# The first gated turn at slot 32 in place of 34, with the value weights split in that turn

## What was changed

The first gated turn begins at slot 32 in place of 34, and all later turns, with the pairs placed by them, come two slots earlier; pairs 4 and 5 stay at slots 28 and 38. The mixes of the last channel tile go from slots 34 and 36 to slot 32. The splits of the eight value-weight tiles go from slots 26 to 36 to slots 35 to 42.

```diff
-GATE_AT = 34
-FIRST_PAIRS, TURN_PAIRS = [0, 7, 14, 21], [-6, 4]
-PAIR_AT = FIRST_PAIRS + [GATE_AT + turn * TURN_SLOTS + at for turn in range(STEPS - 2) for at in TURN_PAIRS]
+GATE_AT = 32
+FIRST_PAIRS, TURN_PAIRS = [0, 7, 14, 21, 28, 38], [-6, 4]
+PAIR_AT = FIRST_PAIRS + [GATE_AT + turn * TURN_SLOTS + at for turn in range(1, STEPS - 2) for at in TURN_PAIRS]
...
-FIRST_MIX = [10, 16, 19, 19, 24, 26, 34, 36]
+FIRST_MIX = [10, 16, 19, 19, 24, 26, 32, 32]
...
-SPLIT_SLOTS = [8, 11, 15, 17, 18, 23, 24, 25, 26, 29, 30, 31, 32, 34, 35, 36]
+SPLIT_SLOTS = [8, 11, 15, 17, 18, 23, 24, 25, 35, 36, 37, 38, 39, 40, 41, 42]
```

## What the kernel has to compute

```python
scores = scale * np.matmul(q, k.transpose(0, 1, 3, 2))
cum = np.cumsum(np.maximum(s, 0.0), axis=-1)
bias = -(cum[:, :, :, None] - cum[:, :, None, :])
scores = np.where(causal, -1000000000.0, scores + np.minimum(bias, 0.0))
attn = np.exp(scores - np.max(scores, axis=-1, keepdims=True))
attn = attn / (np.sum(attn, axis=-1, keepdims=True) + 1e-09)
x = np.matmul(attn, v)                       # heads side by side: (B, S, 512)
...
xk = mu_k * x + (1.0 - mu_k) * x_prev        # the gated layer; x_prev: one row back
xr = mu_r * x + (1.0 - mu_r) * x_prev
k = np.maximum(xk @ w_k, 0.0)                # 512 -> 1024, the hidden groups
v = k * k @ w_v                              # 1024 -> 512, the value groups
x = 1.0 / (1.0 + np.exp(-(xr @ w_r))) * v
...
h = np.maximum(x.transpose(0, 2, 1) @ w_tok1, 0.0) @ w_tok2    # the mixer layer
u = x + h.transpose(0, 2, 1)
out = u + np.maximum(u @ w_ch1, 0.0) @ w_ch2
```

## Baseline

| | before |
|---|---|
| median of the runs | 921.35 us |
| the profiled execution's own time, and its span | 919.9 us, 917.9 us |
| TensorE busy | 874.0 us, 95% of the span |
| VectorE, ScalarE, GpSimd busy | 506.4, 378.8, 397.7 us |
| mean granted TensorE clock | 0.988 |
| TensorE in the chain that ended last | 75% |

### One profiled run, no edit

The page is one execution under the profiler, slowest core; times in us unless marked ns, Lnnn a source line. Parts: engine busy times, 40 slices in busy tenths (PEclk is TensorE's granted clock), DMA queues, the critical chain, the costliest instruction groups (busy, mean ns, idle before and its releaser), DMA issues.

```text
span 917.9 us, 16480 instructions
## 1 busy us (share of the span) xinstructions
PE 874.0 (95%) x5797; PEld 769.5 (84%) x5797; DVE 506.4 (55%) x1193; ACT 378.8 (41%) x950; POOL 397.7 (43%) x684
## 2 busy tenths in 40 slices
PE   5877789999999999999999999999999999999998
PEld 4766578998889988998899997888888888888898
DVE  3566657878868788777866754124322522342232
ACT  2567656566665575656734442111111112111111
POOL 4378986766867769677655606300000000000000
PEclk9999889999999999999999999999999999999999
DMA  4652212141231310413013114100110020010010
GB/s 103 196 157 65 66 40 54 33 97 40 60 84 27 92 52 27 101 38 86 1 61 140 46 58 158 52 0 1 46 52 1 24 75 1 1 47 1 1 46 24
DMA packets 79968, 51.74 MB, mean 56 GB/s; under 512 B 60240, under 2 KB 69072, under 8 KB 79888
## 3 DMA queue, kind: packets, MB, share of 16 engines
q1 hardware_dynamic: 79888, 50.70, 18.9%
HBM read 41.17 MB, written 9.51 MB: 55 GB/s over the span
## 4 chain that ended last, share of the span: by engine, by line
PE 75%; issue 8%; POOL 7%; DVE 4%; ACT 3%; DMA 1%; SPq 1%; DVEq 0%; POOLq 0%; ACTq 0%
PE psum L174 58%; PE psum L783 5%; PE psum L739 4%; PE psum L754 3%; POOL sq L662 2%; POOL v_hl L584 2%; ACT z L971 2%; PE psum L720 2%; DVE p_t L1175 1%; POOL z L598 1%; PE psum L764 1%; POOL k_lo L666 1%; PE psum L850 1%; DVE z L1157 1%; PE psum L875 1%
## 5 line engine op out<-in xcount | busy, mean ns | idle before, releaser
L1315 DVE SCALAR_TENSOR_TENSOR hid_lo<-psum,hid_hi 128x512 fp32r<-128x512 f32 (+1 forms) x60 | 38.3, 638 | 154.5 <-ACT hid_hi L1082 154.5
L1082 ACT ACTIVATE hid_hi<-psum 128x512 fp32r<-128x512 f32 (+1 forms) x60 | 33.4, 557 | 201.3 <-PE psum L174 201.3
L598 POOL TENSOR_SCALAR z<-cum_k,cum_qp 128x128 f32<-128x128 f32 (+4 forms) x160 | 92.9, 589 | 39.8 <-DMA cum_k<-cum_scratch 32.5
L971 ACT ACTIVATE z<-z,z_min 128x128 f32<-128x128 f32 (+4 forms) x160 | 95.4, 598 | 35.7 <-DVE z_min L1157 35.4
L174 PE MATMUL psum<-u_hi,c_hi 128*128 128x512 f32 (+1 forms) x240 | 90.3, 376 | 0.0
L174 PE MATMUL psum<-hid_hi,c_hi 128*128 128x512 f32 (+1 forms) x240 | 90.0, 375 | 0.0
L174 PE MATMUL psum<-hid_hi,c_lo 128*128 128x512 f32 (+1 forms) x240 | 88.6, 369 | 0.0
L174 PE MATMUL psum<-u_hi,c_lo 128*128 128x512 f32 (+1 forms) x240 | 88.6, 369 | 0.0
L174 PE MATMUL psum<-hid_lo,c_hi 128*128 128x512 f32 (+1 forms) x240 | 88.6, 369 | 0.0
L174 PE MATMUL psum<-u_lo,c_hi 128*128 128x512 f32 (+1 forms) x240 | 88.5, 369 | 0.0
L1157 DVE CUSTOM_DVE_ANT_0 z<-psum,z 128x128 f32<-128x128 f32 (+4 forms) x160 | 70.7, 478 | 24.8 <-PE psum L739 17.0
(11 more groups left out here) (131 smaller groups left out, 2170.1 us busy)
## 6 DMA issues: line engine op xcount, KB each, us to landing
cum_k<-cum_scratch SPq DMA_DIRECT2D x32, 288.0 KB, 3.7
q_raw<-in_q SPq DMA_DIRECT2D x32, 144.0 KB, 2.7
k_raw<-in_k SPq DMA_DIRECT2D x32, 144.0 KB, 3.0
mixed_scratch<-gate SPq DMA_DIRECT2D x32, 144.0 KB, 1.7
x_t<-mixed_scratch SPq DMA_DIRECT2D x8, 576.0 KB, 4.5
out<-o_sb SPq DMA_DIRECT2D x18, 256.0 KB, 2.0
v_raw<-in_v SPq DMA_DIRECT2D x32, 128.0 KB, 2.4
c_raw<-in_moe_w_ch SPq DMA_DIRECT2D x4, 768.0 KB, 6.5
```

The source lines that it names most:

```text
L598: done = nc.gpsimd.tensor_scalar(z_view(h, i), cum_k[0:r, h, 0:n], -1.0, cum_qp[0:r, i, h:h + 1], ALU.mult, ALU.add)
L971: nc.scalar.activation(w, w, ACT.Exp, bias=z_min[0:SIZE[i], h, i:i + 1], scale=-1.0, accum_out=z_sum[0:SIZE[i], p % 2, i, h:h + 1]).then_i ...
L1082: nc.scalar.activation(hid[f % 3][0][:, 0, 0:WIDTH[j]], s_bank[f % 2][:, 0:WIDTH[j]], ACT.Relu)\
L1315: nc.vector.scalar_tensor_tensor(lo, s_bank[f % 2][:, 0:WIDTH[j]], 0.0, hi.bitcast(F32), ALU.max, ALU.subtract).then_inc(hid_lo, 1)
```

## Measured

Slower: a run takes 1.6% more time than it did.

The changed kernel takes 934.93 us (median of four runs, 933.14 to 936.94), the kernel before 920.89 us (median of four runs, 920.1 to 922.37). The ratio is 1.0158, with a 95% interval of 1.0137 to 1.0178: the change makes the kernel 14 us slower.

A forecast was written before the change was run, and what follows sets the result against it. GpSimd's in-order queue was taken to bound the time before about 140 us, TensorE after it. Up to 8 us saved, less 2 to 4 us of new TensorE waits, net about 5 us, gave 916.5 us, range 911.5 to 921.5.

The forecast's parts named there:

- the splits in GpSimd's queue, ahead of the last mix's low part: Before the third gated slot: TensorE idles 2.77 us for xm_lo, which GpSimd makes only after value-weight splits of 1.27 us each.
- The saving of up to 8 us: Before the hidden groups: fillers 1.2 us, the xm_lo wait 2.8, low clock about 3, smaller waits perhaps 1.
- the fillers of two slots: Before the gated turn: two slots dropped, whose TensorE filler took about 0.6 us each, saving 1.2 us.
- the waits, put at 2.8 and 1 us: Before the hidden groups: TensorE's wait for xm_lo, 2.8 us, and smaller waits, perhaps 1 us, would be saved.
- the clock, put at 3 us: In 130 to 140 us: TensorE busy 9.11 us at mean granted clock 0.66, read as about 3 us lost.
- what is saved there reaches the end: After about 140 us TensorE is busy nearly all the time, so time saved before it should reach the end.
- the give-back: Beside the hidden groups: eight splits, 10.2 us, fall on GpSimd with 11.9 us free; 2 to 4 us new TensorE waits.
- The way to the other side: Hidden groups: GpSimd falls behind, TensorE stands, its clock falls; 11 us lost, about 924 us; slower by over 0.3%: 0.12.
- no gated work runs up to about 140 us: Up to about 140 us the first pairs' attention runs without gated work, and TensorE is not the limit there.

## Looking back

### Why the prediction was wrong

The prediction was 916.5 us: up to 8 us saved ahead of the hidden groups, 2 to 4 us given back beside them. The kernel took 934.93 us.

The main cause of the slower kernel is GpSimd's work, and its in-order queue, beside the hidden groups of the first turn. With the change, the biases of pair 5 and seven of the value-weight splits stand behind the first hidden square (GpSimd's square of a hidden group's result, which the value groups need): from the first hidden to the first value group GpSimd has 28.0 us of work, where it had 12.8 us, and the stretch takes 39.0 us in place of 22.7 us, 16.3 us more. With pair 5's biases alone issued two slots earlier the changed kernel took 925.61 us in place of 934.93 us and the stretch 29.8 us; with the splits alone put back to their old slots it took 926.55 us and the stretch 32.7 us. The two removals are worth 9.2 and 6.3 us of the stretch, each by itself. They need not add: about 2.7 us of the 16.3 us, on balance, is TensorE work that only moved into the stretch, which neither removes, and the two together were not run. For the biases it is their place in the queue that costs, since the same biases ran ahead of the square in idle time; for the splits only their presence in the stretch is shown to cost, since with each split issued ahead of the square of its slot the stretch stayed at 39.0 us.

Point by point:

- That the splits in GpSimd's queue, ahead of the last mix's low part, bound the time before the hidden groups: right for one wait, wrong for the stretch. TensorE's 2.77 us wait for that low part is gone, and the granted clock in 130 to 140 us is 1.00, where it was 0.66. But another wait of 2.03 us, for VectorE's scaling of the attention output, is there in its place, and in 110 to 120 us the clock is now 0.83, where it was 1.00. In the whole lead, from pair 4's first transposes to the first hidden group, TensorE is idle for 5.1 us, before for 5.3 us. With the splits alone put back a wait of 2.63 us for the low part was there again, and the lead took 31.5 us, against 30.9 us with the splits moved.
- The saving of up to 8 us: the lead is 7.1 us shorter, but that this is near 8 us is luck. About 3.5 us of it is work that only moved behind the first hidden product, 2.5 us for pair 4's last 23 matmuls and 1.0 us for the transposes of pair 5's q and k. The 3.6 us left over are less than half of the 8 us; the fillers of two slots are gone, as forecast (1.2 us), but the waits, put at 2.8 and 1 us, gave 0.3 us on balance, and the clock, put at 3 us, rose over the lead only from 0.87 to 0.91.
- That what is saved there reaches the end: wrong. From the first value group to the end the kernel takes 4.2 us longer; every run with pairs 4 and 5 at their new place against the turn has 2.5 to 4.8 us of this, and the run with the splits alone moved has none. TensorE's busy time in it is 2.5 us longer, with ten transposes of pair 5 more and a clock of 0.83 in 180 to 190 us, and its idle time 1.7 us longer; what each of these makes was not taken apart.
- The step that failed is the give-back: 2 to 4 us of new TensorE waits were estimated. The stretch grew by 16.3 us: 8.6 us of new idle time of TensorE, and 7.7 us of busy time, 2.7 us of which are the work that moved in and the rest goes with the lower clock, 0.87 in place of 1.00. The estimate set the 10.2 us of the splits against 11.9 us of free GpSimd time in 140 to 170 us, but that free time belonged to the old order, in which four of pair 5's five biases were done before the first square, by 141.4 us. The change keeps pair 5 at its slot and moves the turn two slots up, so 6.1 us of biases come into the same stretch: 15.2 us more work where 11.9 us were free, and 7.3 us of idle time just ahead of it that an in-order queue could not use. The prediction named these biases in half a sentence and gave them no price.
- The way to the other side, GpSimd falling behind in the hidden groups with TensorE standing and its clock falling, is what happened; the chance given to it was 0.12 and its time 924 us, 11 us too short. TensorE waits there for 2.2, 2.6 and 3.3 us at a time, and the granted clock in the four windows from 150 to 190 us is 0.81 to 0.84, means that lie between its two levels of 1.2 and 2.4 GHz, where it was 1.00 before.
- That no gated work runs up to about 140 us is a misreading of small weight: in the kernel before TensorE's first gated product starts at 122.79 us.

The sum of the stretches closes: 7.1 us less from pair 4's first transposes to the first hidden group, 16.3 us more from there to the first value group, 4.2 us more from there to the end, and 1.8 us more up to pair 4, where the change takes only one split away and where kernels that are the same up to there differ by up to 3.4 us. With rounding that is 15.2 us between the spans, and 14.0 us between the medians.

The rival cause, that ScalarE's copy of pair 4's last outputs (which waits for TensorE work behind the first hidden group) holds back the first ReLU, is real but small: with that copy alone moved one slot later the first square came 3.2 us sooner behind the first hidden product and the kernel took 931.46 us, the stretch 37.2 us. The splits alone, moved in the kernel before, cost 6.6 us in the stretch and gave back 4.0 us earlier, 1.0 us of it up to pair 4, within the variation there: 922.42 us. Whether the change would gain with both the splits put back and the biases moved was not run.

### What to carry to other kernels

When a stage is moved against another, list for every in-order engine what now stands behind the first operation that waits for the moved stage, and price all of it: work that used to fill idle time ahead of that operation becomes load behind it. Free time of an engine in a profile belongs to the order in which it was measured, so compare new work with it only after everything that moves has been moved on paper. A wait removed upstream is worth no more than what the next queue downstream can take.

### What the runs showed of the hardware

VectorE's subtraction k_lo, which reads two operands from SBUF, takes 0.45 us with GpSimd idle, and up to 3.37 us beside GpSimd's splits. VectorE's timeline of the kernel before, at a time when GpSimd has nothing to do from 155.10 to 156.22 us:

```profile
155.15 0.45 DVE L1236 TENSOR_TENSOR k_lo<-sq,k_hi 128x288 fp32r<-128x288 f32 x1
```

VectorE's timeline of the changed kernel:

```profile
158.82 1.50 DVE L1236 TENSOR_TENSOR k_lo<-sq,k_hi 128x288 fp32r<-128x288 f32 x1 [4.04 <-POOL sq L662]
...
163.84 3.37 DVE L1236 TENSOR_TENSOR k_lo<-sq,k_hi 128x288 fp32r<-128x288 f32 x1 [2.03 <-POOL sq L662]
```

GpSimd's timeline of the same kernel at these times:

```profile
158.75 1.26 POOL L681 TENSOR_TENSOR wv_lo<-wv_raw,wv_hi 128x512 fp32r<-128x512 f32 x1
...
163.78 1.27 POOL L681 TENSOR_TENSOR wv_lo<-wv_raw,wv_hi 128x512 fp32r<-128x512 f32 x1
165.01 0.66 POOL L662 TENSOR_TENSOR sq<-rel 128x288 f32<-128x288 f32 x1
165.64 1.26 POOL L681 TENSOR_TENSOR wv_lo<-wv_raw,wv_hi 128x512 fp32r<-128x512 f32 x1
167.36 0.67 POOL L662 TENSOR_TENSOR sq<-rel 128x288 f32<-128x288 f32 x1 [0.46 <-DVE k_lo L1236]
```

The first k_lo starts 0.07 us behind a split and ends 0.31 us after it; the second ends 0.31 us after the last of three GpSimd operations in a row, and only then can GpSimd's next square, which waits for it, begin. The run with ScalarE's copy moved has the same: 3.37 us, ending 0.31 us after the last of three. With the splits put back the first k_lo took 0.46 us, although GpSimd had begun a pair of biases 0.05 us ahead of it, as VectorE's and GpSimd's timelines of that kernel show.

```profile
154.96 0.46 DVE L1236 TENSOR_TENSOR k_lo<-sq,k_hi 128x288 fp32r<-128x288 f32 x1 [2.81 <-POOL sq L662]
```

```profile
154.91 1.77 POOL L598 TENSOR_SCALAR z<-cum_k,cum_qp 64x576 f32<-64x576 f32 x2
```

So a part of what the splits cost is likely this: the 3.37 us one is on the chain of waits and ahead of a TensorE wait of 3.30 us. How much of the splits' 6.3 us it makes was not measured by itself. The Trainium skill, "SBUF — State Buffer", section "Who interferes with whom", says that a VectorE instruction with two SBUF inputs contends with a GpSimd instruction that reads SBUF, and, of another VectorE mode that takes the same ports, that whoever issues first holds them for the whole instruction while the other is fully blocked. The trace agrees for the first k_lo (1.50 us beside a split of 1.26 us); for the second it shows more, a block through three GpSimd instructions in a row, and beside the biases, which read SBUF too, it shows none (0.46 us); whether GpSimd gave way there is not shown.
